# Chunked attention, a dense layer and routed experts: the routing's dot products over thirteen half-steps in place of twelve

## The edit

In a tile with attention, the number of dot products at each half-step goes from (2, 4, 1, 4, 1, 3, 1, 3, 1, 3, 1, 3) to (2, 3, 1, 4, 1, 3, 1, 3, 1, 3, 1, 3, 1). Half-step 1 has three in place of four, and half-step 12 has one, which stands between the attention's stages B and B2 there, and ahead of `route_a`. All dot products after the fifth move back by one place. The last tile, without attention, keeps its order.

```diff
-        DOTS_AT = {True: (2, 4, 1, 4, 1, 3, 1, 3, 1, 3, 1, 3), False: (3,) * 9}
+        DOTS_AT = {True: (2, 3, 1, 4, 1, 3, 1, 3, 1, 3, 1, 3, 1), False: (3,) * 9}
```

## What the kernel has to compute

```python
# x: attention's output, 4608 x 512
h = x @ w_in
r = np.maximum(h, 0.0)
x = (s * (r * r) + b) @ w_out            # the dense layer
...
do_compute = (x @ w_skip) > 0            # the ninth dot product of a token
logits = xc @ w_gate                     # the other eight
e_idx = np.argmax(logits, axis=1)
gate_w = probs[np.arange(len(xc)), e_idx]
...
y[mask] = gate_w[mask, None] * (np.maximum(xc[mask] @ w1[e], 0.0) @ w2[e])
out[do_compute] = xc + y
```

## Where the time went without the edit

| what | value |
|---|---|
| time, median of 3 runs | 1318.35 us (1317.8 to 1319.61) |
| profiled execution: own time, span | 1321.45 us, 1319.7 us |
| TensorE busy | 1309.1 us, 99% |
| VectorE busy | 915.5 us, 69% |
| ScalarE busy | 790.5 us, 60% |
| chain that ended last | PE 93%, DVE 4% |
| dot products (L1313) | 297, 241.9 us, mean 815 ns |
| g_lo (L1292) | 192, 125.7 us, mean 655 ns |

### One profiled run, no edit

One profiled execution on the slowest core, in us unless ns is written; L12 is line 12 of the kernel. 1 busy time (PEld: TensorE's weight loads), 2 busy tenths in 40 slices (PEclk: granted clock), 3 DMA queues, 4 the chain that ended last, 5 costly groups with the idle time before them and its releaser, 6 DMA issues.

```text
span 1319.7 us, 20850 instructions
## 1 busy us (share of the span) xinstructions
PE 1309.1 (99%) x6950; PEld 1152.3 (87%) x6950; DVE 915.5 (69%) x2165; ACT 790.5 (60%) x1777; POOL 364.5 (28%) x330
## 2 busy tenths in 40 slices
PE   8999999999999999999999999999999999999999
PEld 7997989999898999999899999988787788888887
DVE  5767869798796969888796978867649762232232
ACT  4776757677685857767585867746447652222222
POOL 6222333242332323233342423211121111111111
PEclk9999999999999999999999999999999999999999
DMA  7432303131131303113131312143729631111110
GB/s 284 156 126 75 108 26 124 29 120 49 53 112 37 111 26 122 47 54 111 37 112 40 109 45 94 39 144 73 255 89 320 241 130 40 48 40 40 47 39 27
DMA packets 61578, 124.66 MB, mean 94 GB/s; under 512 B 11848, under 2 KB 20296, under 8 KB 61360
## 3 DMA queue, kind: packets, MB, share of 16 engines
q1 hardware_dynamic: 44496, 88.98, 20.7%
q10 hardware_dynamic: 10880, 20.97, 4.6%
q0 software_dynamic: 6112, 13.56, 3.2%
HBM read 99.14 MB, written 27.08 MB: 96 GB/s over the span
## 4 chain that ended last, share of the span: by engine, by line
PE 93%; DVE 4%; ACT 1%; DMA 1%; issue 1%; ACTq 0%; SPq 0%; POOL 0%; DVEq 0%
PE h_ps L765 29%; PE y_ps L780 29%; PE y_ps L891 12%; PE h_ps L877 12%; PE pair_ps L746 4%; PE pair_ps L728 2%; PE pair_ps L885 2%; DVE weights_lo L1286 1%; PE t_ps L735 1%; DMA expert_raw<-in_w 1%; PE t_ps L863 1%; DVE products L1313 1%; ACT weights_hi L998 0%; PE h_ps L681 0%; DVE g_lo L1292 0%
## 5 line engine op out<-in xcount | busy, mean ns | idle before, releaser
L765 PE MATMUL h_ps<-rows_t_hi,weights_lo 128*128 128x384 f32 (+1 forms) x772 | 261.0, 338 | 0.2 <-DVE rows_t_lo L1246 0.2
L765 PE MATMUL h_ps<-rows_t_hi,weights_hi 128*128 128x384 f32 (+1 forms) x772 | 260.3, 337 | 0.0
L765 PE MATMUL h_ps<-rows_t_lo,weights_hi 128*128 128x384 f32 (+1 forms) x772 | 258.9, 335 | 0.0
L1313 DVE SCALAR_TENSOR_TENSOR products<-scratch,wide 128x512 f32<-128x512 f32 x297 | 241.9, 815 | 8.5
L780 PE MATMUL y_ps<-weights_hi,g_lo 128*128 128x512 f32 x576 | 229.7, 399 | 1.8 <-DVE g_lo L1292 1.7
L780 PE MATMUL y_ps<-weights_lo,g_hi 128*128 128x512 f32 x576 | 227.2, 394 | 0.0
L780 PE MATMUL y_ps<-weights_hi,g_hi 128*128 128x512 f32 x576 | 226.2, 393 | 0.0
L1073 ACT ACTIVATE scratch<-h_ps 128x384 f32<-128x384 f32 x192 | 94.5, 492 | 209.4 <-PE h_ps L765 208.0
L1292 DVE TENSOR_TENSOR g_lo<-scratch,g_hi 128x384 fp32r<-128x384 f32 x192 | 125.7, 655 | 78.6 <-ACT g_hi L998 74.2
L998 ACT ACTIVATE rows_t_hi<-pair_ps 64x256 fp32r<-64x256 f32 (+2 forms) x195 | 86.3, 442 | 116.7 <-PE pair_ps L885 113.1
L765 PEld LDWEIGHTS h_ps<-rows_t_hi,weights_lo 128*128 128x128 f32 x772 | 145.1, 188 | 12.2 <-DVE rows_t_lo L1246 4.4
(11 more groups left out here) (189 smaller groups left out, 2486.3 us busy)
## 6 DMA issues: line engine op xcount, KB each, us to landing
qk_raw<-in_qk SPq DMA_DIRECT2D x60, 512.0 KB, 3.5
expert_raw<-in_w ACTq DMA_DIRECT2D x30, 512.0 KB, 5.9
expert_raw<-in_w SPq DMA_DIRECT2D x22, 512.0 KB, 5.6
out<-scratch SPq DMA_DIRECT2D x12, 768.0 KB, 3.7
x_rows<-scratch SPq DMA_DIRECT2D x12, 768.0 KB, 5.8
v_raw<-in_v SPq DMA_DIRECT2D x66, 128.0 KB, 2.1
scratch<-in_w ACTq DMA_DIRECT2D x10, 512.0 KB, 5.6
wide<-in_w_out SPq DMA_DIRECT2D x7, 512.0 KB, 5.8
```

Of the source, the lines that this page charges most:

```text
L765: mm = pe.matmul(h_ps[f % 2][:, begin:end], w[:, f // PAIR, kt, fs], x[:, z, kt, begin:end], start=kt == 0 and n == 0, stop=kt == KT - 1 a ...
L1313: dve.scalar_tensor_tensor(products[:, :], x2_sb[:, t, :], 1.0, gate_w[:, e, :], ALU.mult, ALU.mult, accum_out=logits[:, t, e:e + 1]).then ...
```

## Expected

The prediction took TensorE to bound the kernel. Almost nothing gained at half-step 1 and a delay that just fits at half-step 12 summed to 0 us, a few tenths either way per tile: 1318.3 us, range 1316.4 to 1320.8.

## On the chip

The kernel needs nearly the same time, 0.35% less.

| | before | after |
|---|---|---|
| time, median (10 runs each) | 1318.71 us (1317.06 to 1321.65) | 1314.33 us (1313.62 to 1316.02) |
| ratio | | 0.9965, 95% interval 0.9956 to 0.9975 |
| profiled execution: own time, span | 1321.45 us, 1319.7 us | 1314.01 us, 1312.2 us |
| PE busy | 1309.1 us | 1305.5 us |

The change makes the kernel 4.4 us faster (3.3 to 5.8 us by the interval). The forecast was 1318.3 us, no change.

The account below looks back on a forecast made before the run.

Parts of the forecast that it names:

- Step 1: Whole kernel: the change can bring only what TensorE loses to VectorE, 1.2 us by its waits from 150 to 1000 us.
- Step 2: Half-step 1: one dot fewer starts g_lo of half-step 2 some 0.7 us sooner, worth about nothing.
- Step 3: Half-step 12: the new dot delays the routing's first half and g_lo of half-step 13 by about 0.6 us, just fitting.
- The estimate of when TensorE reads that g_lo: Half-step 13 of the traced tile: TensorE reads g_lo at about 325.8 us, after a delayed end at 325.6.
- TensorE sets the time: Whole kernel: TensorE is busy for 99% of the span, and the chain that ended last is 93% TensorE.

## Afterwards

### Why the prediction was wrong

The forecast was no change (1318.3 us, 1316.4 to 1320.8). The kernel took 1314.33 us after and 1318.71 us before, a gain of 4.4 us.

**The main cause.** In the first tile that carries routing work, near 114.5 us, VectorE's g_lo for half-step 2 and a subtraction of GpSimd's (the low part of a chunk's q) start within 0.2 us of each other. With four dot products in half-step 1, GpSimd was first, by 0.19 us. g_lo then took 1.64 us in place of 0.56, two later VectorE operations met GpSimd's as well, and the score sum, for which TensorE's first stage D of the attention waits, was done 2.4 us later. TensorE stood still for 2.1 us and soon behind that it ran products 0.43 us apart in place of 0.23, at the 1.2 GHz level: 2.2 + 1.7 = 3.9 us in this one tile. With three dots, g_lo was first by 0.54 us and all of this vanished. Two runs show it. The new counts in that tile alone took 1316.11 us against 1319.66. And with the old counts, but GpSimd's subtraction held back in that tile until ScalarE's second copy of the same chunk was done (it then started 0.34 us behind g_lo), the kernel took 1315.95 us against 1319.82.

**Step 1, the upper bound of the gain, failed.** The prediction said that the change could bring only what TensorE loses to VectorE, 1.2 us by its waits from 150 to 1000 us. The bound is the right kind, but the window was wrong: the dot products start at 108 us, and a wait of 2.1 us, which ended at 127.8 us, lay outside it. Over 100 to 1000 us it is the longest wait of TensorE. The bound also left out what a wait does to the clock: 1.7 us more, for a wait of 2.1.

**Step 2, what one dot fewer in half-step 1 brings, failed.** It was priced as 0.7 us of VectorE time at a place where TensorE doesn't wait, so as nothing. That was read from a later tile, where g_lo starts at 270.39 and GpSimd at 270.68, in the good order. The first tile has the same code and the other order. There GpSimd's first subtraction starts 3.00 us behind g_lo of half-step 0 (105.48, 108.48), in the later tile 3.74 us behind it (260.85, 264.59); VectorE's second dot product starts 3.30 us behind that g_lo in both. So in the first tile this dot came 0.30 us behind GpSimd and took 1.66 us, in the later one 0.44 us ahead and took 0.69, and at g_lo of half-step 2 VectorE was 0.45 us later against GpSimd than in the later tile. Why GpSimd starts earlier in the first tile stays open. Taking one dot out moved g_lo by 0.73 us against GpSimd; that turned an order, and the order decided 2.4 us of VectorE time. In the later tiles the relief was small but not nothing, 0.1 to 0.14 us per tile, since the score sum ended only 0.14 us before TensorE came to it; the traces show this relief wherever ten dots in place of eleven stand ahead of that sum. With the new counts in tiles 2 to 10 alone the kernel took 1317.79 us against 1319.66.

**Step 3, the price at half-step 12, was too high.** The prediction took 0.6 us of delay, with 1.41 us for the dot and 0.68 for the small operation behind it, both from half-step 10. There GpSimd works beside VectorE; at half-step 12 it has nothing to split. The dot took 0.68 us, the small operation 0.17, the idle time of 1.37 us took them in, and g_lo of half-step 13 was not late at all. Even two dots there cost nothing (1314.38 us, against 1319.82 before on the same chip). The estimate of when TensorE reads that g_lo (325.8 us) was wrong too, but nothing hung on it in the end: the product that reads it started at 325.22, 0.26 us behind the end of g_lo, so by my estimate from these two times a real delay of 0.6 us would have cost about 0.3 us a tile. That the forecast of nothing for this half-step came true is luck in this part: two errors cancelled.

**What held.** TensorE sets the time. The tail of the change is worth nothing by itself: with one dot moved from half-step 11 to 12 and the front left alone, the kernel took 1319.78 us against 1319.62.

**What the change's form had to do with it.** Little. With the dot moved to half-step 3, and thus as many dots ahead of the score sum as before and none at half-step 12, the kernel took 1315.03 us against 1319.66. What counts most is that g_lo of half-step 2 comes ahead of GpSimd in the first routed tile, and three dots in half-step 1 see to that. A dot taken from half-step 3 instead left that collision in place but made room for the next g_lo to come ahead of GpSimd, with a wait of 0.6 us, and took 1316.37 us. No version tried was faster than the changed kernel by more than the intervals allow.

**What stays open.** The traces account for 4.8 to 5.2 us within the ten tiles, the medians for 4.4 (3.3 to 5.8). The first tile alone and the other nine alone add up to 3.55 + 1.87 = 5.4 us. These agree within their intervals but settle no term to better than about 1 us.

### What to carry to other kernels

When a change moves work in a repeated stage, ask the waits of the engine that sets the time over the whole stretch that the change touches, and look at the first repetition by itself: it can meet other neighbours than the steady ones. When a VectorE operation's duration varies between places (0.56 and 1.64, 0.69 and 1.41 us), look at what GpSimd runs at that moment before moving work by a fraction of a microsecond: the price of a place is that of its neighbours, and an order that is decided by 0.2 us can be turned by any edit ahead of it. A cure that leaves less to chance may be to order the two engines, as the single wait on ScalarE's copy did; whether it holds under other edits was not tried.

### What the runs showed of the hardware

VectorE operations with both inputs in SBUF were held up until GpSimd's subtraction was about over when that had started first, and not when they themselves had: g_lo took 1.64 us when it started 0.19 us behind (it ended at 116.37 us, the subtraction at 115.96) and 0.55 to 0.56 when 0.29 to 0.54 us ahead. The score sum, which reads one input from PSUM, took 0.85 to 0.86 us with GpSimd at work beside it and without. The Trainium skill, page "SBUF — State Buffer", section "Who interferes with whom", says this: an instruction of VectorE with two inputs in SBUF contends with one of GpSimd that reads SBUF, and who comes first blocks the other fully. The traces agree, as far as VectorE is concerned.

The small `row_sum_eps` operation took 0.17 us alone and 0.68 us behind GpSimd's subtraction. The same section of the Trainium skill's page "SBUF — State Buffer" names this kind of operation (tensor_scalar) among those that can contend with GpSimd, when their operands meet certain conditions. The 0.68 us agree; no run here tests the conditions.

A pause of 2.1 us of TensorE was followed by a granted clock of 0.66 from 128 to 133 us in both profiles of the kernel before and with only the tail changed, and of 0.74 with the new counts in tiles 2 to 10 alone, where the stall ended 1.4 us later in the window. Behind pauses of 0.6 us, and of 0.8 and 0.6 us one after the other, it was 1.00.
